# Attention in front of two expert layers: q loaded in rows of six tokens, and one k-v block matrix for both heads

**Trace summary.** The page is one execution under the profiler, slowest core; times in us unless marked ns, Lnnn a source line. Parts: engine busy times, 40 slices in busy tenths (PEclk is TensorE's granted clock), DMA queues, the critical chain, the costliest instruction groups (busy, mean ns, idle before and its releaser), DMA issues.

```text
span 1092.0 us, 18707 instructions
## 1 busy us (share of the span) xinstructions
PE 1075.7 (98%) x5900; PEld 947.8 (87%) x5901; DVE 817.0 (75%) x1329; ACT 526.0 (48%) x1014; POOL 698.9 (64%) x684
## 2 busy tenths in 40 slices
PE   8999999999999999999999999999999999999997
PEld 7997999899989889888989888899887788888885
DVE  4877888888886688888895778888875566666663
ACT  4783544454444344444534453454433356565653
POOL 2497877789868788789876877777734333333321
PEclk9999999999999999999999999999999999999999
DMA  9956887778722165877742243887739839969991
GB/s 240 256 147 198 282 284 268 267 268 283 261 85 87 59 222 173 303 269 270 270 172 78 78 156 134 300 298 272 267 132 351 297 126 337 359 209 364 373 393 80
DMA packets 104306, 252.98 MB, mean 232 GB/s; under 512 B 9806, under 2 KB 49742, under 8 KB 95787
## 3 DMA queue, kind: packets, MB, share of 16 engines
q1 hardware_dynamic: 97792, 237.54, 64.1%
q0 software_dynamic: 6240, 14.47, 3.9%
q10 hardware_dynamic: 203, 0.05, 0.0%
HBM read 173.09 MB, written 79.98 MB: 232 GB/s over the span
## 4 chain that ended last, share of the span: by engine, by line
PE 74%; POOL 10%; DMA 6%; DVE 4%; issue 4%; ACT 1%; SPq 1%; ACTq 0%; POOLq 0%; DVEq 0%
PE ps L1499 24%; PE ps L1500 24%; PE ps L1501 24%; DMA w_raw<-in_moe_w_dram 4%; POOL w_lo L543 2%; DVE x_rows L1087 1%; POOL w_lo L538 1%; POOL w_sums L527 1%; DMA q<-in_q_dram 1%; POOL dispatched_rows L608 1%; POOL w_sums L532 1%; DVE hT_lo L1076 1%; POOL w_sums L528 1%; POOL w_sums L530 1%; POOL x_ops_lo L576 1%
## 5 line engine op out<-in xcount | busy, mean ns | idle before, releaser
L1499 PE MATMUL ps<-w_hi,hT_hi 128*128 128x512 f32 x576 | 227.4, 395 | 2.5 <-DVE x_rows L1087 1.4
L1499 PE MATMUL ps<-x_ops_hi,w_hi 128*128 128x384 f32 x672 | 225.8, 336 | 0.0
L1501 PE MATMUL ps<-w_hi,hT_lo 128*128 128x512 f32 x576 | 225.3, 391 | 0.0
L1500 PE MATMUL ps<-w_lo,hT_hi 128*128 128x512 f32 x576 | 225.1, 391 | 0.0
L1501 PE MATMUL ps<-x_ops_hi,w_lo 128*128 128x384 f32 x672 | 225.0, 335 | 0.0
L1500 PE MATMUL ps<-x_ops_lo,w_hi 128*128 128x384 f32 x672 | 224.8, 335 | 0.0
L1087 DVE SCALAR_TENSOR_TENSOR x_rows<-ps,dense_probs,x_rows 128x512 f32<-128x512 f32 x270 | 192.6, 739 | 15.5 <-PE ps L1501 15.3
L552 POOL TENSOR_TENSOR w_lo<-w_raw,w_hi 128x512 fp32r<-128x512 f32 x96 | 148.2, 1565 | 12.2 <-ACT w_hi L786 8.0
L793 ACT ACTIVATE product<-ps 128x384 f32<-128x384 f32 x48 | 23.6, 491 | 238.2 <-PE ps L1501 238.2
L1499 PEld LDWEIGHTS ps<-w_hi,hT_hi 128*128 128x128 f32 x576 | 108.2, 188 | 26.3 <-DVE x_rows L1087 4.0
L1499 PEld LDWEIGHTS ps<-x_ops_hi,w_hi 128*128 128x128 f32 x672 | 126.2, 188 | 2.2
(11 more groups left out here) (240 smaller groups left out, 2079.2 us busy)
## 6 DMA issues: line engine op xcount, KB each, us to landing
w_slots<-split_parts SPq DMA_DIRECT2D x66, 1024.0 KB, 13.7
w_raw<-in_moe_w_dram SPq DMA_DIRECT2D x96, 512.0 KB, 3.6
ahead_raw<-in_moe_w_dram SPq DMA_DIRECT2D x64, 512.0 KB, 6.9
split_parts<-ahead_hi SPq DMA_DIRECT2D x64, 512.0 KB, 4.5
split_parts<-ahead_lo SPq DMA_DIRECT2D x64, 512.0 KB, 5.7
row_tile<-dispatched_rows POOLq DMA_DIRECT2D x76, 64.0 KB, 6.6
kv<-in_k_dram SPq DMA_DIRECT2D x16, 288.0 KB, 8.1
kv<-in_v_dram SPq DMA_DIRECT2D x16, 288.0 KB, 8.5
```

The costliest lines, as they stand in the source:

```text
L1499: mm(out_, ah, bh, start=(first and m == 0), stop=False, skip_group_check=not final or not first)
L1500: mm(out_, ah, bl, start=False, stop=False, skip_group_check=not final or not first)
L1501: last = mm(out_, al, bh, start=False, stop=(final and m == n - 1), skip_group_check=not final or not first)
```

**Starting point.**

| what | value |
| --- | --- |
| time, median of 3 runs | 1093.87 us (1092.31 to 1095.9) |
| the profiled execution: its time, its span | 1093.86 us, 1092.0 us |
| TensorE busy | 1075.7 us (98%) |
| VectorE busy | 817.0 us (75%) |
| GpSimd busy | 698.9 us (64%) |
| ScalarE busy | 526.0 us (48%) |
| granted TensorE clock, mean | 0.998 of full |
| DMA over the span | 252.98 MB, mean 232 GB/s, 104,306 packets |
| chain that ended last | PE 74%, POOL 10%, DMA 6%, DVE 4% |

**Computes.**

```python
kv = np.einsum('bhsd,bhse->bhde', k, v)          # (4, 8, 576, 64) each
out = np.einsum('bhsd,bhde->bhse', q, kv)
x = out / sqrt(mean(out * out, -1) + 1e-6) * g_norm
x = x.transpose(0, 2, 1, 3).reshape(2304, 512)   # tokens x features
# first layer, 4 experts, all dense: p = probs / sum(probs)
x = sum_e p[:, e] * (relu(x @ w1[e]) @ w2[e])    # w1 512x1024, w2 1024x512
# second layer, 8 experts, each token goes to the one with the largest cosine
out[token] = gate * (relu(x[token] @ w1b[e]) @ w2b[e])
```

**Modification.** q is loaded as k and v are: both heads in one transfer, six tokens a partition. Token order inside a batch changes with it: column (g, t, p) of `x_raw` is token 6p + 2g + t. q is turned by twelve products with the identity, one for each token of the row and head, the two heads into the two halves of the partitions, so that the 128 partitions of `qT` hold both heads' dimensions of one token set. The k-v matrix of a unit is then one 128x128 matrix with one head's block in each corner of the diagonal; ScalarE's two copies fill it, and VectorE's two copies of the other blocks are gone. The output products are six instead of twelve, each of 128 columns. The probabilities and the token numbers are put in the new order by twelve small VectorE copies each: the numbers at the very start, the probabilities in the first dense step; the four transposes of the probabilities on TensorE are gone, and TensorE no longer waits for the probabilities in the first unit. (Context lines are cut.)

```diff
@@ -109,7 +109,7 @@
     kv = [at(f"kv{s}", [NP_, 2, 2, KHD], F32, (o if s < 2 else kvq23) + 9216 * (s % 2)) for s in range(KVS)]
-    qs = [at(f"q{s}", [NP_, QG, 2, 2 * DH], F32, (o if s < 2 else kvq23) + 9216 * (s % 2) + 6144) for s in range(KVS)]
+    qs = [at(f"q{s}", [NP_, 2, QG, 2 * DH], F32, (o if s < 2 else kvq23) + 9216 * (s % 2) + 6144) for s in range(KVS)]
     yn = at("attn_rows", [NP_, 2, QW], F32, o + 18432)
@@ -118,12 +118,13 @@
     qT = at("qT", [P, 2, 2, QH], F32, o2)
-    kvb = at("kv_blocks", [P, 2, 2, P], F32, o2 + 4608)
+    kvb = at("kv_blocks", [P, 2, P], F32, o2 + 4608)
     sq = at("squares", [NP_, QW], F32, o2 + 6656)
...
     esq = at("emb_sq", [E2, D], F32, kvq23 + 18432)
-    prow = at("probs_rows", [TT, P * E1], F32, kvq23 + 20480)
+    prow = at("probs_rows", [NP_, B, 2 * QG * E1], F32, kvq23 + 20480)
+    pid = at("ids_by_row", [NP_, B, 2 * QG], F32, kvq23 + 20480 + 4 * B * 2 * QG * E1)
     xs = at("row_tile", [P, 2, ROW], F32, o)
@@ -185,6 +186,8 @@
     powers = keep("powers", [P, 2])
+    token_id = keep("token_ids", [P, TT])
+    row_number = keep("row_number", [P, 1])
     unread = keep("unread", [P, 1])
@@ -222,14 +225,14 @@
         kv_in, q_in = [sem(f"kv_in{s}") for s in range(KVS)], [sem(f"q_in{s}") for s in range(KVS)]
-        in_done, in_copied, kv_copied = sem("in_done"), sem("in_copied"), sem("kv_copied")
+        in_done, in_copied = sem("in_done"), sem("in_copied")
         o_done, o_squared, o_summed, rms_done = sem("o_done"), sem("o_squared"), sem("o_summed"), sem("rms_done")
...
         enT_cleared, lgt_done, lgt_copied = sem("enT_cleared"), sem("lgt_done"), sem("lgt_copied")
-        p_step = sem("p_step")
+        p_step, probs_placed, ids_by_row_made, ids_placed = sem("p_step"), sem("probs_placed"), sem("ids_by_row_made"), sem("ids_placed")
         w1_in, w2_in, w1_summed, w1_hi, w2_hi = sem("w1_in"), sem("w2_in"), sem("w1_summed"), sem("w1_hi_done"), sem("w2_hi_done")
@@ -266,8 +269,7 @@
 
-        k_u, v_u = seq(k), seq(v)
-        q_h = q.rearrange("b (u two) s d -> (b u) two s d", two=2).rearrange("u two (g p t) d -> u two p g (t d)", t=2, p=NP_)
+        q_u, k_u, v_u = seq(q), seq(k), seq(v)
         w1a_u = w1a.rearrange("e (c p) (f n) -> e f p c n", p=P, n=FQ)
@@ -276,14 +278,14 @@
         out_bank = [psf[0:NP_, (2 + 2 * s) * 512:(2 + 2 * s) * 512 + QW] for s in range(2)]
-        xT_bank = psf[:, 6 * 512:6 * 512 + QW].rearrange("m (g t p) -> m g p t", t=2, p=P)[:, :, 0:NP_, :]
+        xT_bank = psf[:, 6 * 512:6 * 512 + QW].rearrange("m (g t p) -> m g t p", t=2, p=P)[:, :, :, 0:NP_]
         KV0 = 512 + 320
...
             b, c = u // KC, u % KC
-            return xf[:, b * SPB:(b + 1) * SPB, c, :].rearrange("m g (p t) -> m g p t", t=2)
+            return xf[:, b * SPB:(b + 1) * SPB, c, :].rearrange("m g (t p) -> m g t p", t=2)
 
@@ -337,8 +339,7 @@
                     sp.dma_start(kv[s][:, n], t[u]).then_inc(kv_in[s], 16)
-                for h in range(2):
-                    sp.dma_start(qs[s][:, :, h, :], q_h[u, h]).then_inc(q_in[s], 16)
+                sp.dma_start(qs[s][:, :, :, :].rearrange("p h g n -> p h (g n)"), q_u[u]).then_inc(q_in[s], 16)
 
@@ -496,7 +497,7 @@
             g = nc.gpsimd
-            g.memset(kvb[:, :, :, :], 0.0).then_inc(consts_made, 1)
+            g.memset(kvb[:, :, :], 0.0).then_inc(consts_made, 1)
             g.memset(ident[:, :], 0.0).then_inc(consts_made, 1)
@@ -518,6 +519,9 @@
 
+            g.iota(row_number[:, :], [[0, 1]], base=0, channel_multiplier=1, allow_small_or_imprecise_dtypes=True).then_inc(consts_made, 1)
+            g.iota(pid[:, :, :], [[S, B], [1, 2 * QG]], base=0, channel_multiplier=2 * QG, allow_small_or_imprecise_dtypes=True).then_inc(ids_by_row_made, 1)
+
             def w1_sums(k):
@@ -581,8 +585,9 @@
                 pool.wait_ge(xo_lo_pool, OPS + 2 * t)
-                g.iota(acc[:, TPT * t:TPT * (t + 1), D + 1], [[P, TPT]], base=TK * t, channel_multiplier=1,
-                       allow_small_or_imprecise_dtypes=True).then_inc(ids_made, 1)
+                if t == 0:
+                    pool.wait_ge(ids_placed, 12)
+                g.tensor_copy(acc[:, TPT * t:TPT * (t + 1), D + 1], token_id[:, TPT * t:TPT * (t + 1)]).then_inc(ids_made, 1)
 
@@ -721,7 +726,7 @@
                 act.dma_start(gcol[DH:P, :], g_norm.rearrange("(d a) -> d a", a=1)).then_inc(gain_loaded, 16)
-                act.dma_start(prow[:, :], probs.rearrange("(t p) e -> t (p e)", p=P)).then_inc(probs_loaded, 16)
+                act.dma_start(prow[:, :, :], probs.rearrange("(b p j) e -> p b (j e)", b=B, p=NP_)).then_inc(probs_loaded, 16)
 
@@ -729,7 +734,7 @@
                     hp = slice(h * DH, (h + 1) * DH)
-                    A(kvb[hp, s, h, hp], psf[hp, KV0:KV0 + DH], ACT.Copy).then_inc(in_copied, 1)
+                    A(kvb[hp, s, hp], psf[hp, KV0:KV0 + DH], ACT.Copy).then_inc(in_copied, 1)
 
@@ -973,21 +978,15 @@
             V.memset(enT[:, :, :], 0.0).then_inc(enT_cleared, 1)
-            dve.wait_ge(en_norm, 2)
-            V.tensor_scalar(enn[:, 2:3], enn[:, 1:2], 1e-6, None, ALU.add).then_inc(en_step, 1)
-            dve.wait_ge(en_step, 1)
-            V.reciprocal(enn[:, 3:4], enn[:, 2:3]).then_inc(en_step, 1)
-            dve.wait_ge(en_step, 2)
-            V.tensor_scalar(embs[:, :], embs[:, :], enn[:, 3:4], None, ALU.mult).then_inc(en_step, 1)
-
-            def copy_kv(u, s):
-
-                dve.wait_ge(in_copied, 3 * u + 3)
-                if u == 0:
-                    dve.wait_ge(consts_made, 1)
-                for h in range(2):
-                    hp, other = slice(h * DH, (h + 1) * DH), slice((1 - h) * DH, (2 - h) * DH)
-                    V.tensor_copy(kvb[other, s, h, other], psf[hp, KV0:KV0 + DH]).then_inc(kv_copied, 1)
+
+            def embedding_scale():
+
+                dve.wait_ge(en_norm, 2)
+                V.tensor_scalar(enn[:, 2:3], enn[:, 1:2], 1e-6, None, ALU.add).then_inc(en_step, 1)
+                dve.wait_ge(en_step, 1)
+                V.reciprocal(enn[:, 3:4], enn[:, 2:3]).then_inc(en_step, 1)
+                dve.wait_ge(en_step, 2)
+                V.tensor_scalar(embs[:, :], embs[:, :], enn[:, 3:4], None, ALU.mult).then_inc(en_step, 1)
 
@@ -1010,37 +1009,56 @@
 
+            def first_of(from_, to):
+
+                j = (from_ - to) % 4
+                return j, (3 * j + from_ - to) // 4
+
+            def place_ids():
+
+                dve.wait_ge(ids_by_row_made, 1)
+                for from_ in range(3):
+                    for to in range(4):
+                        j, t = first_of(from_, to)
+                        V.tensor_copy(token_id[to * Q:(to + 1) * Q, t:TT:3],
+                                      pid[from_ * Q:(from_ + 1) * Q, :, :].rearrange("p b j -> p (b j)")[:, j:2 * QG * B:4]).then_inc(ids_placed, 1)
+
+            def place_probs():
+
+                dve.wait_ge(probs_loaded, 16)
+                for from_ in range(3):
+                    for to in range(4):
+                        j, t = first_of(from_, to)
+                        V.tensor_copy(pr[to * Q:(to + 1) * Q, t:TT:3, :],
+                                      prow[from_ * Q:(from_ + 1) * Q, :, :].rearrange("p b (j e) -> p (b j) e", e=E1)[:, j:2 * QG * B:4, :]).then_inc(probs_placed, 1)
+
             def constants():
 
+                dve.wait_ge(probs_placed, 12)
+                V.tensor_reduce(prs[:, :], pr[:, :, :], AX.X, ALU.add).then_inc(p_step, 1)
                 dve.wait_ge(p_step, 1)
-                V.tensor_reduce(prs[:, :], pr[:, :, :], AX.X, ALU.add).then_inc(p_step, 1)
+                V.tensor_scalar(prs[:, :], prs[:, :], 1e-9, None, ALU.add).then_inc(p_step, 1)
                 dve.wait_ge(p_step, 2)
-                V.tensor_scalar(prs[:, :], prs[:, :], 1e-9, None, ALU.add).then_inc(p_step, 1)
+                V.reciprocal(prs[:, :], prs[:, :]).then_inc(p_step, 1)
                 dve.wait_ge(p_step, 3)
-                V.reciprocal(prs[:, :], prs[:, :]).then_inc(p_step, 1)
-                dve.wait_ge(p_step, 4)
                 V.tensor_tensor(pr[:, :, :], pr[:, :, :], prs[:, :].unsqueeze(2).to_broadcast([P, TT, E1]), ALU.mult).then_inc(p_step, 1)
                 V.memset(two[:, :], 0.0).then_inc(p_step, 1)
-                dve.wait_ge(p_step, 6)
+                dve.wait_ge(p_step, 5)
                 V.memset(two[:, 0:2], 1.0).then_inc(p_step, 1)
...
 
-            copy_kv(0, 0)
+            place_ids()
+            embedding_scale()
             dve.wait_ge(enT_done, 1)
-            V.tensor_copy(pr[:, :, :], ps[:, 6, KC * E2:KC * E2 + E1 * TT].rearrange("p (e t) -> p t e", e=E1)).then_inc(p_step, 1)
             dve.wait_ge(enT_cleared, 1)
...
             for u in range(UNITS):
-                if u < UNITS - 1:
-                    copy_kv(u + 1, (u + 1) % 2)
                 if u >= 1:
...
                 sums(u)
-                if u == 1:
-                    constants()
 
@@ -1099,8 +1117,7 @@
 
-            dve.wait_ge(p_step, 7)
```

(30 more changed lines are left out.)

**Forecast.** TensorE, VectorE and loads were taken to bound the attention together; units falling from about 3.4 to about 3.05 us gave 4.9 us over 14 units, kept to the end as about 5 us: 1089.2 us, range 1086.0 to 1093.0.

**Effect.** Change in run time: +1.6%.

The changed kernel took 1110.95 us (median of 6 runs, 1106.99 to 1114.8) against 1093.01 us for the kernel before in the same comparison: a ratio of 1.016, 95% interval 1.0139 to 1.018. It is slower by 17.9 us, where 5 us less were forecast.

What follows compares the result with a forecast made beforehand.

Steps and rivals of the forecast that it cites:

- The reading of TensorE's rows: Attention units: twelve output products become six, 1.31 to about 0.66 us; TensorE comes to 2.75 to 3.2 us a unit.
- the estimate for turning q: Attention: q's six transposes, 0.55 us a unit, become twelve products at 53 ns, 0.64 us, or 1.1 us without overlap.
- The place of the twelve copies: First dense step: twelve small VectorE copies ordering the probabilities take about 3 us, expected to be slack.
- The gain from larger packets: Attention loads: 576 packets a unit instead of 960, at 19 ns each, cut loads from 3.40 to 2.95 us.
- The stage is level between TensorE, VectorE and the loads: Attention: TensorE needs 3.30 us a unit, loads 3.40, VectorE is busy 7.63 of 8 us; relieving TensorE alone gains little.
- VectorE's relief: Attention: VectorE loses two copies a unit, 0.47 us, and comes to about 2.9 us.
- what was lost in the attention was hardly made up for later: After the attention: TensorE is the limit to the end, so the attention's gain stays, about 5 us.
- The strongest way to a slower kernel: Packets cost nothing, loads stay at 260 GB/s, first-dense-step copies hold TensorE 2 to 3 us: 1096 us; slower given 0.06.

**Why the prediction was wrong.**

The kernel was forecast to get 5 us faster, to 1089.2 us, and got 17.9 us slower, 1110.95 against 1093.01 us. Two causes, each shown alone, carry most of it: q was turned by ordinary fp32 products where it had been transposed, and twelve tiny VectorE copies sat beside a busy GpSimd in front of a sum that TensorE needed.

**The reading of TensorE's rows failed.** The prediction took the group of 12 instructions at the outputs for twelve products, and expected six to halve it, from 1.31 to 0.66 us a unit. They were six products already: the loops of the kernel before run over three row groups and two heads, those of the changed kernel over six sets of tokens, and each fp32 product is two instructions in the trace. In the changed kernel the group still has 12 and takes 1.39 us. For the same reason the estimate for turning q was wrong: the 24 instructions of the k-v products, 35 ns each, are twelve products. The prediction charged twelve times 53 ns, 0.64 us, where twelve products are 24 instructions; they measured 1.09 us (46 ns an instruction) against 0.55 for the six transposes. It named 1.1 us as well, for products that don't overlap; that this is the measured number is luck, since the reason was another. So a unit went from 3.30 to 3.82 us at best, not to 2.75 to 3.2, and the first dense product started 9.7 us later. About 3 of the 9.7 us are stops of TensorE of up to 1.35 us inside its groups (seven units took 4.1 us more than at their best pace, against 1.0 us in the kernel before), for which the prediction had no term; stops inside groups came only in the kernels that turn q by twelve products. Alone, the turning is enough: the kernel before, with its six transposes written as six products and nothing else changed, took 1102.14 us against 1094.79, a ratio of 1.0081 (1.0056 to 1.0106). And where the one block matrix was kept but q turned by six transposes, with the copies of the probabilities in the attention, the kernel took 1095.94 us; with the twelve products and the copies in the attention it took 1100.95.

**The place of the twelve copies was called slack, and its cost was mis-sized.** They were counted as about 3 us in the first dense step, before VectorE has anything to add. The changed kernel spent 8.95 us on them, 746 ns each, and the next step's first sum stood behind them, so that TensorE waited 8.2 us. "Nothing to add yet" was beside the point: the wait that ended last was for the next step's first sum, which stood behind the copies. Two runs tie the copies' slowness to GpSimd. Moved into the attention, where GpSimd is idle, the same copies took 170 ns at the median, and the kernel 1100.95 us instead of 1110.95 (ratio to the kernel before 1.0052 instead of 1.016). Left in their place but written as a reduce over an axis of one, they took 168 ns beside the same busy GpSimd, TensorE's wait fell to 1.9 us, and the kernel took 1104.25 us (ratio 1.0091). The first rules out the copies' pattern, the second their place and the transfers beside them. With the old attention work and only these copies late, the kernel took 1102.82 us, a ratio of 1.0068 (1.0046 to 1.009). The two parts by themselves, 0.81 and 0.68 per cent, make 1.5 of the 1.6 per cent. This sum is rough: the first part was measured with wider products, 0.87 us more a unit, where the changed kernel has 0.52 more.

**The clock was left out.** In the 8.2 us without work the granted clock fell. Busy time and clock of the changed kernel (the last columns are the clock, the DMA share and GB/s; 0.50 is 1.2 GHz):

```profile
90.00:94.00 4.00, 0.00 (x0) 0.00 (x0) 3.91 (x4) 0.91 (x2) 4.00 (x4) 1.00 1.03 399
94.00:98.00 4.00, 0.14 (x1) 0.14 (x1) 3.44 (x13) 0.00 (x0) 1.31 (x2) 0.55 1.07 299
98.00:102.00 4.00, 4.00 (x14) 3.95 (x15) 3.29 (x6) 1.05 (x2) 1.37 (x2) 0.59 0.81 247
102.00:106.00 4.00, 4.00 (x19) 3.29 (x19) 3.22 (x6) 0.53 (x1) 2.35 (x3) 1.00 0.00 0
```

It is back at full before 102 us. Products followed every 0.32 us in between and not every 0.17, about 1.5 us lost. This wait of TensorE cost more than its length.

**The gain from larger packets did not reach the time.** The prediction read the rate of the last stage, 393 GB/s, as the price of bytes alone and put the rest of the attention's load time on packets, 19 ns each, so that a unit's loads would fall from 3.40 to 2.95 us. Two stages differ in much more than in packet size. With the same token order and TensorE's old work, q in 1,536-byte packets gave 1095.01 us and in 512-byte packets 1094.09 us, beside 1094.79 us for the kernel before. These times can't price a packet, because TensorE needs its 3.30 us a unit in both. The traces say more: from 20 to 40 us the large packets came in at 284 GB/s and the small ones at 261, which is 3.1 against 3.4 us a unit, and SyncE's queue then stood waiting for TensorE to free slots for 22.0 us against 1.1. So in this pair the loads gained a little over half of what was forecast, and it bought nothing. But a kernel with the same large packets and the copies late loaded at only 251 GB/s in the same stretch, and the changed kernel at 254. What sets the attention's rate between 250 and 290 GB/s was not found.

**What was right.** The stage is level between TensorE, VectorE and the loads. VectorE's relief came: 13.2 of 20 us busy in the changed kernel from 40 to 60 us, 16.1 in the form with transposes and one block matrix, 18.6 before. (By the prediction's own rows, 3.15 us a unit less 0.47, VectorE comes to 2.7 us and not to its 2.9; nothing hangs on it.) And what was lost in the attention was hardly made up for later. This levelness goes with the idea being worth nothing even in its best form: with six transposes, one block matrix and no VectorE copies of blocks the kernel took 1095.94 us, a ratio of 1.0014 (0.9998 to 1.003). One block matrix doesn't shorten TensorE's work, 3.30 us a unit before and after, and the loads took 3.5 us; only VectorE was relieved.

The strongest way to a slower kernel that the prediction named did contain the copies in the first dense step, but at 2 to 3 us of wait. It had one of the two causes, at a third of its size, and nothing of the turning.

**What to carry to other kernels.**

Count products from the program's loops and instructions from the trace, and divide, before a group is costed: here an fp32 product is two TensorE instructions and a transpose one, and a 96x128 block of q takes 236 ns as a product and 92 ns as a transpose. Put small fp32 VectorE copies from SBUF to SBUF where GpSimd is idle, or write them as another instruction: twelve of them took 8.95 us here beside GpSimd's operations of 0.7 to 1.3 us, and 2.35 us as a reduce. Work put in front of an engine's next critical instruction isn't in slack because the engine has little to do there: look for who waits for what stands behind it. And one lightened engine pays only if it was the limit alone. By the same token, a time can't tell what a packet costs while another engine sets the pace: read the rate of the loads and the waits of the queue that issues them.

**What the runs showed of the hardware.**

- Twelve fp32 copies of 32x24 elements between SBUF tiles: 168 to 1,227 ns each beside GpSimd, 155 to 172 ns without it; the same movement as a reduce over an axis of one: 158 to 172 ns beside GpSimd.
- In the attention k and v come in packets of 1,536 bytes. With q, a third of the bytes, in packets of 1,536 bytes too, the loads ran at 251 to 284 GB/s from 20 to 40 us (six kernels), with 512 bytes at 257 to 261 (three), with 256 bytes at 256 (one). The kernels' times don't tell the sizes apart.
- TensorE, in the changed kernel, stopped in the middle of one group of products of the attention for 1.06 us and once for 1.35 us with nothing in the profile that released it ("issue"). Three kernels turn q by twelve products, and all three stop behind the same instructions: the changed one, the one with the early copies (1.7 us at the outputs) and the one with the reduce (1.7 us). From one stop to the next TensorE started 125 or 126 products, with as many weight loads; and 2.5 to 3.1 us before each stop ended, the profile has a transfer of 0.02 MB on a queue that it calls "instruction". These kernels issue 132 products and weight loads in a unit of 3.82 us. The kernel before (96 in 3.30 us) and the one with six products for q (108 in 4.17 us) have such transfers too, but no stops inside groups between 31 and 62 us. This looks as if TensorE waited for its next block of instructions when it used them up fastest. That is argued from where the stops lie, and no run tests it.
